# Search round reordered, slot inversion in bfloat16 groups of eight tiles, expert boundaries of the second layer kept in registers

**Profiler page.** The page is one execution under the profiler, slowest core; times in us unless marked ns, Lnnn a source line. Parts: engine busy times, 40 slices in busy tenths (PEclk is TensorE's granted clock), DMA queues, the critical chain, the costliest instruction groups (busy, mean ns, idle before and its releaser), DMA issues.

```text
span 1359.1 us, 35269 instructions
## 1 busy us (share of the span) xinstructions
PE 1234.5 (91%) x10332; PEld 1209.6 (89%) x10333; DVE 806.8 (59%) x2524; ACT 555.2 (41%) x1378; POOL 423.9 (31%) x511
## 2 busy tenths in 40 slices
PE   6985444799999999999999999999999999999996
PEld 6885433799999999999999998999999999999996
DVE  7997777857666666676766754443534454343332
ACT  3443222025345434453444432544544455444443
POOL 1002100013443434334343343333333334333333
PEclk9996566579999999999999999999999999999998
DMA  8994100001312222121213131331311331311111
GB/s 243 296 295 160 62 0 0 1 24 35 105 43 97 69 79 96 46 98 47 98 42 105 35 108 52 105 106 46 101 44 42 104 103 40 104 47 40 47 47 40
DMA packets 72453, 110.52 MB, mean 81 GB/s; under 512 B 10446, under 2 KB 57297, under 8 KB 72434
## 3 DMA queue, kind: packets, MB, share of 16 engines
q1 hardware_dynamic: 43090, 54.82, 12.2%
q0 software_dynamic: 18624, 44.60, 11.1%
q10 hardware_dynamic: 10720, 10.88, 2.6%
HBM read 78.34 MB, written 33.37 MB: 82 GB/s over the span
## 4 chain that ended last, share of the span: by engine, by line
PE 74%; DVE 10%; issue 7%; DMA 5%; ACT 1%; ACTq 1%; POOL 1%; DVEq 1%; POOLq 0%; SPq 0%
PE wide L955 29%; PE bank L943 23%; PE wide_a L943 8%; PE bank L934 3%; PE bank L920 3%; DMA rows<-z_rows,idx 3%; PE wide_a L972 2%; DVE state L1131 2%; DVE feed L1118 2%; DVE x_in L1178 1%; PE wide_a L965 1%; PE bank L1006 1%; DVE worse_bf L1171 1%; DVE best L1170 1%; DMA z_rows<-z 1%
## 5 line engine op out<-in xcount | busy, mean ns | idle before, releaser
L1407 DVE SCALAR_TENSOR_TENSOR h_lo<-bank,h_hi 128x256 fp32r<-128x256 f32 x510 | 207.1, 423 | 377.9 <-ACT h_hi L705 367.1
L955 PE MATMUL wide<-w_hi,h_hi 128*128 128x256 f32 x1304 | 369.1, 283 | 0.0
L955 PE MATMUL wide<-w_lo,h_hi 128*128 128x256 f32 x1304 | 361.8, 277 | 0.0
L955 PE MATMUL wide<-w_hi,h_lo 128*128 128x256 f32 x1304 | 361.7, 277 | 0.0
L943 PE MATMUL bank<-x_hi,w_hi 128*128 128x256 f32 x1020 | 291.3, 286 | 7.4 <-DVE h_lo L1407 6.9
L943 PE MATMUL bank<-x_hi,w_lo 128*128 128x256 f32 x1020 | 283.7, 278 | 0.0
L943 PE MATMUL bank<-x_lo,w_hi 128*128 128x256 f32 x1020 | 283.5, 278 | 0.0
L705 ACT ACTIVATE h_hi<-bank 128x256 fp32r<-128x256 f32 x510 | 189.6, 383 | 200.6 <-PE bank L943 174.2
L955 PEld LDWEIGHTS wide<-w_hi,h_lo 128*128 128x128 f32 x1304 | 245.5, 188 | 0.0
L955 PEld LDWEIGHTS wide<-w_lo,h_hi 128*128 128x128 f32 x1304 | 245.5, 188 | 0.0
L955 PEld LDWEIGHTS wide<-w_hi,h_hi 128*128 128x128 f32 x1304 | 245.2, 188 | 0.1
(11 more groups left out here) (225 smaller groups left out, 1992.8 us busy)
## 6 DMA issues: line engine op xcount, KB each, us to landing
w_raw<-in_moe_w_dram SPq DMA_DIRECT2D x32, 1024.0 KB, 7.6
z_rows<-z POOLq DMA_DIRECT2D x40, 260.0 KB, 2.8
f_in<-in_f_logit_dram SPq DMA_DIRECT2D x19, 512.0 KB, 5.4
x_in<-in_x_dram SPq DMA_DIRECT2D x19, 512.0 KB, 6.0
y_rows<-y_tok ACTq DMA_DIRECT2D x19, 512.0 KB, 3.9
rows<-z_rows,idx POOLq DMA_INDIRECT x92
out_dram<-o_rows,token_id POOLq DMA_INDIRECT x90, 2.5
rows<-y_rows,idx POOLq DMA_INDIRECT x82
```

The source lines that it names most:

```text
L955: last = nc.tensor.matmul(z_ps[s][:, 0:D], hs[:, k, s * P:(s + 1) * P], w2_of(w, ws, k), start=(k == 0 and n == 0), stop=(k == FC - 1 and ...
L1407: v.scalar_tensor_tensor(out=h_lo[:, k, :], in0=h_ps[k % HB][:, 0:NB * P], scalar=0.0, in1=h_hi[:, k, :].bitcast(F32), op0=ALU.max, op1=AL ...
```

**Old kernel.**

| | before |
|---|---|
| time, median of 3 (us) | 1358.51 (1357.66 to 1361.3) |
| profiled execution, own time / span (us) | 1360.7 / 1359.1 |
| TensorE matmul busy | 1234.5 us, 91% |
| VectorE busy | 806.8 us, 59% |
| ScalarE busy | 555.2 us, 41% |
| GpSimd busy | 423.9 us, 31% |
| mean granted TensorE clock, share of full | 0.937 |
| chain that ended last | TensorE 74%, VectorE 10%, issue 7%, DMA 5% |

**Reference program.**

```python
def _moe_ref(x, w_gate, w1, w2):
    cap = N // E
    flat = (x @ w_gate).flatten()
    for idx in np.argsort(-flat):
        tok, e = idx // E, idx % E
        if assigned[tok] >= 0 or counts[e] >= cap:
            continue
        assigned[tok] = e; counts[e] += 1
    for e in range(E):
        mask = assigned == e
        out[mask] = np.maximum(x[mask] @ w1[e], 0.0) @ w2[e]

def _moe2_ref(x, w_gate, w_output_gate, w1, w2):
    e_idx = np.argmax(x @ w_gate, axis=1)
    ...
    for e in range(E):
        mask = e_idx == e
        out[mask] = gate_w[mask, None] * eom[mask, e, None] * (np.maximum(x[mask] @ w1[e], 0.0) @ w2[e])
```

**Patch.** It has three parts. In the search round, `width` and `rung` are computed at the start of the round behind `worse_bf`; `floor_w` comes from `met_n`, `width_w` and the old `floor` in two steps, and `floor`, `single` and `shrink` follow behind it. The inversion compares eight tiles at a time in bfloat16; ScalarE scales the column one-hot once by the row number and once by 8(q+1) for group q; TensorE adds the first in `inv_ps` and the second in one of eight places of `tile_ps`, and VectorE works out the tile from value and place. In the second layer each engine keeps the expert's block boundaries in registers and loads the next one inside the block.

```diff
+            if which == 2:
+                expert_regs = (eng.alloc_register(name + "_block"),
+                               (eng.alloc_register(name + "_from"), eng.alloc_register(name + "_to")),
+                               eng.alloc_register(name + "_next"))
+                eng.reg_load(expert_regs[2], starts[0:1, 1:2])
...
-                        b0 = eng.value_load(starts[0:1, bass.ds(e + ws, 1)], min_val=0, max_val=BLOCKS2)
-                        b1 = eng.value_load(starts[0:1, bass.ds(e + ws + 1, 1)], min_val=1, max_val=BLOCKS2)
+                        at, to, after = expert_regs
+                        eng.reg_mov(to[0], to[1])
+                        eng.reg_mov(to[1], after)
+                        b0, b1 = eng.snap(to[0]), eng.snap(to[1])
...
-                            body(known(b0 + i, 0, BLOCKS2 - 1), ws, lambda: split_if(lambda: split(i, 4, PIECES // 4)))
+                            body(eng.snap(at), ws, lambda: split_if(lambda: split(i, 4, PIECES // 4)),
+                                 lambda: eng.reg_load(after, starts[0:1, bass.ds(e + ws + 2, 1)]))
+                            eng.reg_add(at, at, 1)
...
+            for q in range(NSMAX // GRP8):
+                act.wait_ge(s_hot, q + 1)
+                nc.scalar.activation(told[q % 2][:, 0], hot_col[:, q % 2], ACT.Copy,
+                                     scale=row_1[:, 0:1]).then_inc(s_told_p, 1)
+                nc.scalar.activation(told[q % 2][:, 1], hot_col[:, q % 2], ACT.Copy,
+                                     scale=8.0 * (q + 1)).then_inc(s_told_t, 1)
...
-            def second(g, ws, split):
-                hidden(m2, g, range(FC))
+            def second(g, ws, split, load_next):
+                hidden(m2, g, range(0, 4))
+                load_next()
+                hidden(m2, g, range(4, FC))
...
+            for q in range(NSMAX // GRP8):
+                pe.wait_ge(s_told_p, q + 1)
+                pe.wait_ge(s_told_t, q + 1)
+                for i in range(GRP8):
+                    t = q * GRP8 + i
+                    nc.tensor.matmul(inv_ps[:, 0:NS1], hot_row[:, q % 2, i, :], told[q % 2][:, 0, i],
+                                     start=(t == 0), stop=(t == NSMAX - 1), skip_group_check=True)
+                    last = nc.tensor.matmul(tile_ps[:, i // 4, i % 4], hot_row[:, q % 2, i, :], told[q % 2][:, 1, i],
+                                            start=(q == 0 and i % 4 == 0), stop=(q == NSMAX // GRP8 - 1), skip_group_check=True)
+                last.then_inc(s_inv, 1)
...
+                ss(v.tensor_tensor(width[:], shrink[:], width[:], ALU.mult)).wait()
+                v.tensor_scalar(rung[:], jcol[:], width[:, 0:1], floor[:, 0:1], ALU.mult, ALU.add).then_inc(s_rung, 1)
+                ss(v.tensor_scalar(width_w[:], zero_w[:], width[:, 0:1], None, ALU.add))
...
+                ss.wait()
+                ss(v.scalar_tensor_tensor(out=up[:], in0=tot_ps[:, 0:1], scalar=float(NTP * P * E - N), in1=met_n[:],
+                                          op0=ALU.is_equal, op1=ALU.mult)).wait()
+                v.tensor_scalar(floor_w[:], width_w[:], up[:, 0:1], floor[:, 0:1], ALU.mult, ALU.add).then_inc(s_lift, 1)
+
+                ss(v.tensor_tensor(met[:, 0:1], sum_ps[:, 0:1], most_below[:, 0:1], ALU.is_le))
                 ss(v.tensor_scalar(single[:], tot_ps[:, 0:1], float(NTP * P * E - N), None, ALU.is_equal)).wait()
-                ss(v.scalar_tensor_tensor(out=up[:], in0=met_n[:], scalar=-1.0, in1=single[:], op0=ALU.add,
-                                          op1=ALU.mult)).wait()
-                ss(v.scalar_tensor_tensor(out=up[:], in0=up[:], scalar=0.0, in1=width[:], op0=ALU.max,
-                                          op1=ALU.mult)).wait()
-                ss(v.tensor_tensor(floor[:], up[:], floor[:], ALU.add)).wait()
-                v.tensor_scalar(floor_w[:], zero_w[:], floor[:, 0:1], None, ALU.add).then_inc(s_lift, 1)
...
-                ss(v.scalar_tensor_tensor(out=shrink[:], in0=shrink[:], scalar=met_n[:, 0:1], in1=drop[:],
-                                          op0=ALU.is_equal, op1=ALU.mult)).wait()
-                ss(v.scalar_tensor_tensor(out=width[:], in0=shrink[:], scalar=1.0, in1=width[:], op0=ALU.add,
-                                          op1=ALU.mult)).wait()
-                v.tensor_scalar(rung[:], jcol[:], width[:, 0:1], floor[:, 0:1], ALU.mult, ALU.add).then_inc(s_rung, 1)
...
+            for q in range(NSMAX // GRP8):
+                mine_8 = slice(q * GRP8, (q + 1) * GRP8)
+                need_ge(dve, s_inv, q - 1)
+                v.tensor_tensor(hot_row[:, q % 2], count_bf[:, None, :].to_broadcast([P, GRP8, P]),
+                                slot_row[:, mine_8, None].to_broadcast([P, GRP8, P]), ALU.is_equal)
+                v.tensor_tensor(hot_col[:, q % 2], count_bf[:, None, 0:NS1].to_broadcast([P, GRP8, NS1]),
+                                slot_col[:, mine_8, None].to_broadcast([P, GRP8, NS1]), ALU.is_equal).then_inc(s_hot, 1)
+            dve.wait_ge(s_inv, NSMAX // GRP8)
+            one(v.scalar_tensor_tensor(out=tile_i, in0=tile_ps, scalar=0.0,
+                                       in1=back8[:].rearrange("p (b i) -> p b i", b=2)[:, :, :, None].to_broadcast([P, 2, 4, NS1]),
+                                       op0=ALU.is_gt, op1=ALU.mult)).wait()
+            one(v.tensor_tensor(tile_i, tile_i, tile_ps, ALU.add)).wait()
+            one(v.tensor_reduce(tile_of[:], tile_i.rearrange("p b i n -> p n b i"), mybir.AxisListType.XY, ALU.add)).wait()
+            one(v.scalar_tensor_tensor(out=inv_f[:], in0=tile_of[:], scalar=float(P), in1=inv_ps[:, 0:NS1], op0=ALU.mult,
+                                       op1=ALU.add)).wait()
+            v.tensor_scalar(inv1[:, NB:NB + NS1], inv_f[:], -1.0, 0.0, ALU.add, ALU.max).then_inc(s_inv1, 1)
```

More of the change, by code:

```diff
@@ L167, in gated_scan_moe_moe @@
         zero_w = sb("zero_w", [P, P])
+        width_w = sb("width_w", [P, P])
         surplus = sb("surplus", [P, 1])
-        drop = sb("drop", [P, 1])
         tries = sb("tries", [P, 1])
@@ L213, in gated_scan_moe_moe @@
         part_i = sb("part_i", [P, NSMAX], I32)
-        numbers = sb("numbers", [P, NSMAX])
-        slot_row = sb("slot_row", [P, NSMAX])
-        slot_col = sb("slot_col", [P, NSMAX])
+        slot_row = sb("slot_row", [P, NSMAX], BF16)
+        slot_col = sb("slot_col", [P, NSMAX], BF16)
+        back8 = sb("back8", [P, 8])
         LOOK = LOOK1
-        hot_row = sb("hot_row", [P, 4, P])
-        hot_col = sb("hot_col", [P, 4, LOOK])
-        inv_f = sb("inv_f", [P, LOOK])
+        GRP8 = 8
+        assert NSMAX % GRP8 == 0
+        state_bf = state[:].rearrange("p a h w -> p (a h w)").bitcast(BF16)
+        hot_row = state_bf[:, 0:2 * GRP8 * P].rearrange("p (b t n) -> p b t n", b=2, t=GRP8)
+        hot_col = state_bf[:, 2 * GRP8 * P:2 * GRP8 * P + 2 * GRP8 * NS1].rearrange("p (b t n) -> p b t n", b=2, t=GRP8)
+        told = [t[:].rearrange("p h w -> p (h w)").bitcast(BF16)[:, 0:GRP8 * 2 * NS1].rearrange("p (a t n) -> p a t n", t=GRP8, a=2)
+                for t in (decay, feed)]
+        tile_ps = wide[:].rearrange("p (b c) -> p b c", b=2)[:, :, 0:4 * NS1].rearrange("p b (i n) -> p b i n", i=4)
+        tile_i = sig_flat[:, 0:8 * NS1].rearrange("p (b i n) -> p b i n", b=2, i=4)
+        tile_of = sb("tile_of", [P, NS1])
+        inv_f = sb("inv_f", [P, NS1])
         inv1 = sb("inv1", [P, NB + LOOK1], U32)
@@ L323, in gated_scan_moe_moe @@
         s_hot = sem("s_hot")
+        s_told_p = sem("s_told_p")
+        s_told_t = sem("s_told_t")
         s_inv = sem("s_inv")
@@ L464, in known, with moe_loops @@
                                       skip_runtime_bounds_check_because="the branch and the shapes bound it")
-        def moe_loops(eng, which, body, at_expert=None, piece=None):
+        def moe_loops(eng, which, body, name="", at_expert=None, piece=None):
+            if which == 2:
+                expert_regs = (eng.alloc_register(name + "_block"),
+                               (eng.alloc_register(name + "_from"), eng.alloc_register(name + "_to")),
+                               eng.alloc_register(name + "_next"))
+                eng.reg_mov(expert_regs[0], 0)
+                eng.reg_mov(expert_regs[1][1], 0)
+                eng.reg_load(expert_regs[2], starts[0:1, 1:2])
             with eng.Fori(0, E // 2) as pair:
@@ L494, in moe_loops @@
                     else:
-                        b0 = eng.value_load(starts[0:1, bass.ds(e + ws, 1)], min_val=0, max_val=BLOCKS2)
-                        b1 = eng.value_load(starts[0:1, bass.ds(e + ws + 1, 1)], min_val=1, max_val=BLOCKS2)
-                        if at_expert:
-                            at_expert(e + ws + E, ws)
+                        at, to, after = expert_regs
+                        eng.reg_mov(to[0], to[1])
+                        eng.reg_mov(to[1], after)
+                        b0, b1 = eng.snap(to[0]), eng.snap(to[1])
```

(52 more changed lines are left out.)

**Effect.** Change in run time: -1.3%.

| | before | after |
|---|---|---|
| time, median (us) | 1358.59 (1357.66 to 1361.3) | 1341.31 (1339.79 to 1341.58) |
| ratio | | 0.9873, 95% interval 0.9856 to 0.989 |
| profiled execution, own time / span (us) | 1360.7 / 1359.1 | 1339.79 / 1338.2 |

The change takes off 17.3 us by the medians and 20.9 us between the two profiled executions; executions of the old kernel spread over some 9 us (1354.25 to 1363.47 in the runs beside the experiments), and the profiled one of before lies 2.6 above their median of 1358.1. Cutting both traces at the same six events shows where the time went. The edges are the first `best`, the start of `hot_e`, the start of the cast to `slot_col`, the end of `inv1`, the first matmul of the first layer, and the first of the 112 idle matmuls between the layers.

What follows compares the result with a forecast made beforehand. Matmul blocks filling most of the span stay; three serial stretches between them change. Search minus 9, inversion minus 3, its following gap plus 1.5, second layer minus 5.5 sum to minus 16 us: 1342 us, 8 in 10 between 1331 and 1351.

Steps and rivals of the forecast that it cites:

- Search, forecast 9 us: Search, ten rounds of 10.5 us each: net 0.9 us saved a round, minus 9 us.
- The first and the third term: Search round: three dependent steps fewer before `floor_w` save 0.58 us; small steps before the `dead` step cost about 0.25 us.
- The step that failed: Search round: moving `width` and `rung` behind `worse_bf` frees up to 0.6 us between `logits` and `best`.
- The room on TensorE: Search round: TensorE idles about 0.6 us a round for `worse_bf` and takes the freed time with little left over.
- TensorE's transposes: Search, part of the way to slower: they take the search gain; with other losses near 1364 us, slower 0.05.
- Inversion, forecast 3 us: Inversion, 34.7 us of float32 passes on TensorE before: the new bfloat16 groups count as minus 3 us.
- the ring of two buffers: Inversion: a group's whole latency of some 6 us is paid every second group; 10 groups take about 32 us.
- TensorE's sixteen matmuls: Inversion: sixteen bfloat16 matmuls a group, by the strike's 0.14 us each, take about 2.2 us.
- at the low clock nearly everything is given back: Inversion: the groups and tail give back nearly everything at the low clock; TensorE's faster spacing saves about 6 us.
- a gap behind the 28 idle matmuls: Hand-over to the first layer: the idle matmuls (4.9 us) end long before the gathered rows, plus 1.5 us.
- Second layer, forecast 5.5 us: Second layer: TensorE waits 6.9 us for `h_lo` at seven expert switches; boundaries in registers remove 5.5 us.
- The loads inside the blocks: Second layer, part of the way to slower: loads cost what the switches save; with other losses near 1364 us, slower 0.05.

**Why the forecast time came true, and which of its terms did not.**

The forecast was 1342 us, the measured time 1341.3. The main cause of the measured outcome is that three serial stretches off the big matmul blocks became shorter, by 6.0, 6.2 and 7.4 us in the means of the traces: the search (111.8 to 112.6 us with the old round in two traces, 105.1 to 106.9 with the new `floor_w` in six), the inversion (36.0 to 29.8 us) and the second layer (540.5 and 541.4 us with the old loops, 531.8 to 534.7 without). The hand-over to the first layer gives back about 1 us. Together that is 18 to 19 us against 17.3 by the medians.

**Search, forecast 9 us, measured about 6.** The forecast was 0.9 us a round, from three terms: three steps fewer before `floor_w` (0.58), `width` and `rung` taken from the end of the round to behind `worse_bf` (0.6), and 0.25 lost where the new small steps delay the `dead` step. At the lower of the two clock levels a round fell from 10.89 to 10.21 us, by 0.69. The first and the third term were sized right: from the step behind the sums to `floor_w` it is 0.20 us instead of 0.78, and the `dead` step follows `floor_w` after 1.11 us instead of 0.85. The step that failed is the second: the stretch from the end of `logits` to the next `best` fell by 0.42 us, from 0.95 to 0.53, not by 0.6. With nothing left in between, VectorE still waits 0.53 us there for its own `logits`. And 0.25 of the 0.42 came with the rungs put back at the end, where `shrink` alone had left; moving `width` and `rung` brought 0.17. A further 0.09 us went because the step behind the sums now starts 0.69 us after TensorE begins its last sum there, not 0.60.

The room on TensorE was misread as well. Its idle time for `worse_bf` was taken as 0.6 us a round, the 6.1 us of ten rounds divided by ten; 4.25 of them lie in the first two rounds, and a settled round, one of the eight that follow, idles 0.23. In the new order it idles no more, but the matmuls that take `worse_bf` still start 1.74 us after `best`, as before, so TensorE's transposes, which the forecast named as the way to lose the gain, took nothing back. The 10.5 us a round of the forecast also hide that rounds took 10.9 us at a granted clock of 0.50 and 10.3 to 10.5 at 0.66 to 0.67.

Two things outside the forecast shaped the rest. The first two rounds fell from 27.7 to 24.5 us (means of two and of five traces), about 2 us more than twice 0.69: the old round holds six VectorE steps, the new one five, that last far longer there than later. Against that, both traces with the old round were granted 0.66 to 0.67 of the full clock from the fifth or sixth round on, while with the whole new round three of five traces stayed at 0.50 in all eight settled rounds. So the eight settled rounds gave 2.0 to 4.2 us, 3 by the means, where eight times 0.69 would be 5.5.

**Inversion, forecast 3 us, measured 6.2.** The mechanism was right: the ring of two buffers makes each pair of groups pay one whole latency, and with a third buffer, the rest unchanged, the inversion fell to 25.4 us and the kernel to 1336.4. The term that was mis-sized is TensorE's sixteen matmuls: priced at 0.14 us each from other bfloat16 matmuls, those of the search that strike logits, by their busy time over their count, they came 0.067 us apart, about 1.1 us a group instead of 2.2, at a granted clock of 0.50 throughout. In these traces a train at that clock moves one column a cycle of its 1.2 GHz: 80 columns take 0.067 us here, and the search's matmuls of 128 columns start 0.107 us apart inside a batch of five; the 0.14 also held the end of each batch. A pair took 4.85 us instead of 6, the ten groups 26 instead of 32, and the tail 3.5 us as forecast. Hence the step "at the low clock nearly everything is given back" was wrong as well.

By the Trainium skill (TensorE: Matmul & The Clock Gate, Weight-path perf modes) weights that are not float32 load faster when there are 128 of them. The trace agrees as far as it goes: with a new weight load for each matmul the spacing of 0.067 us leaves no time for the load, where the float32 passes over 84 columns came 0.214 us apart; which part of that is the load no run separates.

VectorE's price held: 1.22 and 0.82 us for 1,024 and 640 elements. By the Trainium skill (VectorE: DVE Perf Modes, What auto-detection actually checks) VectorE handles two elements a cycle in a step with two tensor inputs only if every tensor is 16-bit with step 1 or minus 1. An operand repeated along the row has no such step, and the trace agrees, with 0.82 us for 640 bfloat16 elements as for 640 float32 ones.

**Hand-over, forecast plus 1.5 us for a gap behind the 28 idle matmuls, measured plus 0.8 and 1.1 in two traces.** The 28 idle matmuls ended 4.67 us before the rows landed, and the transposes and idle matmuls that followed ran at a granted clock of 0.50 to 0.56 instead of 1.00: 1.11 and 2.41 us instead of 0.66 and 1.47. From the first block on the clock was 1.00; in a second trace of the changed kernel its mean over the first 14 us of the layer was 0.90. The clock is what costs, more than the gap: with three buffers TensorE idled 3.5 us there, was granted 1.00 and the hand-over took 6.9 us as in the kernel before; with the rungs put back at the end of the round it idled 3.4 us, was granted 0.50, and the hand-over took 8.0.

**Second layer, forecast 5.5 us, measured about 7.** The forecast took the waits of TensorE at seven expert switches, 6.9 us, and left 1.4 of them standing; 0.7 stayed. Putting back the old loops alone brought back seven waits for `h_lo`, 7.0 us, and cost 6.7 us in the time. The loads inside the blocks, named in the forecast as part of the way to a slower kernel, cost nothing visible in TensorE's waits.

The total came out right by luck: the search, 3 us too large, and the inversion, 3 us too small, cancel.

**What to carry to other kernels.**

Before a gap is counted as gain, ask what is left of it when its steps are gone: here 0.95 us became 0.53, because the restart behind the last step stays. Idle time summed over a loop is not room in each round: 6.1 us over ten rounds were 0.23 in each settled one. When two things are put back at once, as the chain and `shrink` were kept together here, read the stretches of the trace before the difference is given to one of them. Price a train of matmuls by the spacing of starts in a train and by its columns, not by the busy time over the count. For a ring of buffers write down both bounds, the slowest engine and the whole latency divided by the buffers; here the second was larger, and one more buffer gave 4.9 us.

**What was not expected of the hardware.**

The 48 second matmuls of a block ran in 5.46 or in 5.66 us at the same granted clock of 1.00, block after block: 1 to 4 slow ones of 36 in six traces, 26 and 33 of 36 in the traces of the kernels with only the old search or only the old inversion put back, which lengthened their first layer by 6 to 8 us. The kernel before, which has both, runs at the fast pace. What selects the pace stays open. Undoing parts one by one therefore adds up to 30 us (10.5, 13.1 and 6.7) where the whole change is worth 17.3; only the stages of the traces add up.

In the first rounds of the search single VectorE steps lasted about 1 us longer than in later rounds: six in the first round of the kernel before (1.17 to 1.29 us, later 0.15 to 0.29), five over the first two rounds of the changed one. What they wait for no trace here shows.
